# Transposes moved to the end of the step, one unit behind their scores

### What does this kernel compute?

```python
# q, k, v: 2 batches x 8 heads x 768 x 64; proj 64 x 6
q_bucket = bits(q @ proj > 0); k_bucket = bits(k @ proj > 0)
mask = q_bucket[..., :, None] == k_bucket[..., None, :]
scores = where(mask, (q @ k.T) / sqrt(D), -1e9)
attn = exp(scores - max(scores)); attn /= sum(attn) + 1e-9
x = (attn @ v) as 1536 tokens x 512
h = x @ w_in;  x = (s * relu(h)**2 + b) @ w_out            # 512 -> 2048 -> 512
h = x @ w_in2; out = (h * clip(h + 3, 0, 6) / 6) @ w_out2
```

### What does the change do?

TensorE transposes a unit one step after its scores instead of two (LAG 2 to 1), and does so after the hash or value product of the step instead of before it. VLAG rises by one, so the value parts stay in their steps. ScalarE reads the two halves of the value products at t = 2 and t = 4 instead of t = 3 and t = 5. On VectorE the `pt_lo` of a unit also comes one step sooner, still after the row maximum of the step.

```diff
-LAG = 2
-VLAG = 5
+LAG = 1
+VLAG = 6
...
             for i in range(NU + LAG):
                 h, t = divmod(i, QT)
-                if t == 3 and h:
+                if t == 2 and h:
                     read_products(h - 1, 0)
-                if t == 5 and h:
+                if t == 4 and h and i < NU:
                     read_products(h - 1, 1)
...
-            for i in range(NU + LAG + 1):
+            for i in range(NU + 3):
...
                 if i < NU:
                     row_max(i)
-                if i > LAG:
+                if LAG < i <= NU + LAG:
                     for n in groups_of(i - LAG - 1):
                         turned_low(n)
...
                 if i < NU:
                     scores(i)
                 j = i - LAG
-                if 0 <= j < NU:
-                    for n in groups_of(j):
-                        turn(n)
                 if i in (2, 3):
                     hash_products(1, i - 2)
                 if t == 5 and h + 2 < NH:
...
                 n = j - VLAG
                 if n >= 0 and n % QT < 4:
                     value_products(n // QT, n % QT)
+                if 0 <= j < NU:
+                    for n in groups_of(j):
+                        turn(n)
                 if i == NU + 2:
                     first(1)
```

### Where does the old version spend its time?

One profiled execution on the slowest core, in us unless ns is written; L12 is line 12 of the kernel. 1 busy time (PEld: TensorE's weight loads), 2 busy tenths in 40 slices (PEclk: granted clock), 3 DMA queues, 4 the chain that ended last, 5 costly groups with the idle time before them and its releaser, 6 DMA issues.

```text
span 783.5 us, 10774 instructions
## 1 busy us (share of the span) xinstructions
PE 762.7 (97%) x3744; PEld 649.3 (83%) x3744; DVE 360.2 (46%) x512; ACT 427.2 (55%) x782; POOL 416.5 (53%) x390
## 2 busy tenths in 40 slices
PE   4999999999999999999999999999999999999998
PEld 3898999999988777788888888888888888888886
DVE  4888888888886323342322423232222322232222
ACT  3677787787787444454444544454444444444443
POOL 3355677587565677745454454444544445444451
PEclk9999999999999999999999999999999999999999
DMA  5577769769872363333333434333333443343321
GB/s 152 138 177 180 165 150 206 168 155 202 177 177 61 81 158 89 94 94 96 107 94 94 107 85 105 95 94 107 87 104 94 148 106 84 106 148 95 106 69 54
DMA packets 50197, 94.20 MB, mean 120 GB/s; under 512 B 11064, under 2 KB 13112, under 8 KB 50144
## 3 DMA queue, kind: packets, MB, share of 16 engines
q1 hardware_dynamic: 49984, 93.51, 46.4%
q10 hardware_dynamic: 160, 0.00, 0.0%
HBM read 66.06 MB, written 3.24 MB: 88 GB/s over the span
## 4 chain that ended last, share of the span: by engine, by line
PE 88%; POOL 5%; issue 2%; ACT 1%; DMA 1%; DVE 1%; SPq 1%; ACTq 0%; POOLq 0%; DVEq 0%
PE ring L818 31%; PE out_acc L801 9%; PE ring L842 8%; PE trans L842 8%; PE trans L782 8%; PE trans L840 7%; PE ring L840 7%; PE ring L771 4%; PE ring L770 4%; PE out_acc L752 2%; POOL wi_lo L408 1%; POOL wo_lo L413 1%; DMA y_qk<-lo 1%; DMA proj_raw<-in_proj 1%; POOL lo L343 0%
## 5 line engine op out<-in xcount | busy, mean ns | idle before, releaser
L413 POOL TENSOR_TENSOR wo_lo<-w_raw,wo_hi 128x512 fp32r<-128x512 f32 x96 | 124.6, 1298 | 256.7 <-ACT wo_hi L547 256.7
L818 PE MATMUL ring<-x_hi,wi_hi 128*128 128x512 f32 x384 | 150.4, 392 | 2.6 <-POOL wi_lo L408 2.4
L818 PE MATMUL ring<-x_hi,wi_lo 128*128 128x512 f32 x384 | 149.5, 389 | 0.0
L818 PE MATMUL ring<-x_lo,wi_hi 128*128 128x512 f32 x384 | 149.5, 389 | 0.0
L554 ACT ACTIVATE act_raw<-ring 128x512 f32<-128x512 f32 x96 | 57.4, 598 | 139.8 <-PE ring L818 139.8
L408 POOL TENSOR_TENSOR wi_lo<-w_raw,wi_hi 128x512 fp32r<-128x512 f32 x96 | 127.4, 1327 | 4.5 <-ACT wi_hi L541 4.5
L511 ACT ACTIVATE probs<-ring,neg_max 128x768 f32<-128x768 f32 x96 | 86.8, 904 | 59.7 <-DVE neg_max L639 59.5
L639 DVE TENSOR_REDUCE neg_max<-ring 128x1 f32<-128x768 f32 x96 | 91.7, 955 | 37.5 <-PE ring L771 36.0
L698 DVE SCALAR_TENSOR_TENSOR act_raw<-act_raw,s_col 128x512 f32<-128x512 f32 x48 | 43.6, 909 | 140.1 <-ACT act_raw L554 140.1
L701 DVE SCALAR_TENSOR_TENSOR act_raw<-act_raw,ring 128x512 f32<-128x512 f32 x48 | 33.0, 688 | 156.3 <-ACT act_raw L554 156.3
L649 DVE TENSOR_TENSOR pt_lo<-trans,pt_hi 128x512 fp32r<-128x512 f32 x144 | 93.9, 680 | 3.6 <-ACT pt_hi L519 3.6
(11 more groups left out here) (95 smaller groups left out, 1321.8 us busy)
## 6 DMA issues: line engine op xcount, KB each, us to landing
w_raw<-in_w_in SPq DMA_DIRECT2D x96, 256.0 KB, 2.8
w_raw<-in_w_out SPq DMA_DIRECT2D x96, 256.0 KB, 2.6
raw<-in_qk SPq DMA_DIRECT2D x16, 384.0 KB, 3.6
y_qk<-lo SPq DMA_DIRECT2D x32, 192.0 KB, 5.1
inv_rows<-inv_dram SPq DMA_DIRECT2D x16, 384.0 KB, 5.1
x_qk<-hi SPq DMA_DIRECT2D x31, 192.0 KB, 4.2
y_qk<-hi SPq DMA_DIRECT2D x30, 192.0 KB, 4.8
v_raw<-in_v SPq DMA_DIRECT2D x16, 192.0 KB, 3.8
```

The costliest lines, as they stand in the source:

```text
L413: g.tensor_tensor(wo_lo[u % 2][:], w_raw[:, (2 * u + 1) % RW], words(wo_hi[u % 2][:]), ALU.subtract).then_inc(wo_lo_done, 1)
L818: m = mm(hid[u % 2], a[u % 2][:, w], c[:, x], start=n == 0, stop=n == 3 * KT - 1)
```

### What were the times without the change?

| | |
|---|---|
| time, median of 3 runs | 785.26 us (785.01 to 785.28) |
| profiled execution: its time, its span | 785.28 us, 783.5 us |
| TensorE busy over the span | 762.7 us (97%) |
| VectorE, ScalarE, GpSimd busy | 360.2, 427.2, 416.5 us |
| 100 to 200 us: TensorE, VectorE, ScalarE, GpSimd busy | 99.17, 84.08, 77.86, 73.69 us |
| same transposes of two heads in a row | 161.51 and 176.12 us |
| granted TensorE clock | 1.00 throughout |

### What was expected?

TensorE, almost never idle in attention, was taken to wait for VectorE's hash bits: 1.45 + 0.27 - 0.65 = 1.07 us for each of 14 heads, 15 us, taken as 13; forecast 798 us, range 789 to 804.

### Did it help?

New time over old: 1.0066, so slower.

The changed kernel takes 790.53 us (median of 6 runs, 789.8 to 791.98), the kernel before 785.4 us beside it. The ratio is 1.0066, 95% interval 1.0053 to 1.0079: 5.1 us slower. The profiled execution has a span of 788.1 us (before 783.5). The first matmul of the feed-forward nets (L818) starts at 251.57 instead of 246.91 us, so the whole 4.7 us was lost in the attention stage. (TensorE's last value product starts at 257.53 us before and at 262.19 us after; what of that stage comes later is GpSimd's.)

The account below looks back on a forecast made before the run.

Parts of the forecast that it names:

- the second `pt_lo` ahead of the first hash bits: VectorE, after unit 5's score maximum: two pt_lo (1.28 us) instead of one (0.68) delay the bits; TensorE waits about 1.45 us.
- TensorE's two waits: Per head after the change: about 1.45 us at the first hash product, about 0.27 us in the step after the second.
- In the next step 0.27 us are still lost.: Step after the second hash product: one pt_lo fewer before the second bits, so the 0.65 us loss falls to about 0.27.
- the 0.65 us a head: Step after the second hash product, kernel before: transposes and value product wait about 0.65 us for VectorE; subtracted from the loss.
- two smaller things: Value product no longer following transposes, and ScalarE reading the first half before TensorE needs the bank: 15 us taken as 13.
- a head less its pieces: Attention head of 14.6 us on TensorE, pieces at full rate adding up to 14.0; the rest, about 0.65 us, is waiting.
- ScalarE's first read: ScalarE reads the first half of the value products before TensorE needs the bank; one of two reasons for 13, not 15.
- my first expectations for the new place and for the lag by themselves: Forecasts before those runs: new place about 793 us, or 785 without loss; lag 785 to 787, 789 or above 792.

### Why the direction was right and the size was not

The prediction was 798 us (789 to 804) for a measured 790.5: slower, as forecast, but by 5.1 us and not by 12.6. Two steps of it failed. It put the loss down to the second `pt_lo` ahead of the first hash bits; with that `pt_lo` moved behind the bits the kernel still took 790.5 us. And it put TensorE's two waits at 1.45 and 0.27 us a head, the first by adding up the lengths of VectorE's records, where 1.25 and nothing were measured. In 14 heads that is 6.6 of the 7.5 us between forecast and measurement.

**The main cause.** From the scores of a head's unit 5 to value part 0 two steps later, VectorE has seven operations (two row maxima, three `pt_lo`, two hash bits), and TensorE waits for the hash bits among them. The change takes two of five groups of transposes out of this stretch, 0.87 us by the chain, and leaves VectorE's seven operations in it. Those need 4.78 us back to back; before, VectorE waited about 0.24 us for TensorE among them, and that is all that could be saved. The stretch only shrank from 5.28 to 5.05 us, while the rest of the head, where TensorE does those transposes now, grew from 9.35 to 10.04. Net 0.46 us a head, 5.6 us in twelve heads. What shows it: taking one `pt_lo` out of the stretch, with everything else of the change kept, cut the stretch to 4.46 us, left the rest at 10.03, and the kernel took 781.9 us instead of 790.5. That the rest grew because of the moved transposes is read off the order of the instructions; no run moved these two groups alone with the shorter lag and the earlier reads kept.

**"The second `pt_lo` ahead of the first hash bits costs 1.45 us."** This was the step to the whole loss. The wait is real and in the forecast place: the hash product at t = 0 starts 1.25 us late. But it is where VectorE's seven operations hold TensorE up, not what makes the stretch long. With one of the two `pt_lo` moved behind the bits the wait fell from 1.10 to 0.50, 0.42 appeared ahead of the value product, and the time stayed at 790.5. With a `pt_lo` taken out of the stretch the wait was still about 0.5 in most heads, and the time fell to 781.9. With only one `pt_lo` ahead of the bits because the lag was left at two, the kernel even took 798.1.

**The size of that wait.** The prediction added the lengths of the records: from the start of the maximum to the hash product 3.09 us (172.21 to 175.3). It took 2.87 (176.82 to 179.69). VectorE's operations that wait for nothing start 0.07 to 0.09 us before the record of the one in front ends: the hash bits last from 178.89 to 179.55 by their record, the next maximum starts at 179.48. The Trainium skill has a sentence on this in "VectorE: DVE Perf Modes", section "The DRAIN you can't avoid": a next operation that is not held starts earlier. This trace fits it, with those 0.07 us, but doesn't show which operations are held.

**"In the next step 0.27 us are still lost."** None is: the value product starts 0.17 us after the last score matmul, TensorE's plain rhythm. The prediction gives no working for the 0.27, but lengths of records added up come near it: maximum, `pt_lo` and second hash bits are 0.94 + 0.67 + 0.66 = 2.27 us by their records, and from the end of the first bits (179.55) to the end of the second (181.60) it took 2.05, 0.22 less and just in time. This term alone is 14 x 0.27 = 3.8 us of the miss.

**What comes back.** The prediction gave back the 0.65 us a head that the step after the second hash product lost before, and 2 us in all for two smaller things. The 0.65 is right: 0.16 us ahead of the transposes at 176.12 and 0.50 ahead of the value product at 177.49, which could have started at 176.99. (The prediction's other way to it, a head less its pieces, is loose: with 0.18 us a score matmul the pieces add up to 14.1 and not to 14.0; with 0.175 it is 14.0.) One of the smaller things was named wrongly. The prediction says that ScalarE's first read frees the bank in time, but value part 2 didn't wait for that one before: it starts at 170.15, right behind four transposes from 169.79. About 0.16 us were lost at the first hash product, which starts at 173.00, after ScalarE's second read has ended at 172.85. So the sum should have been 1.25 + 0 - 0.65 - 0.16 = 0.44 us, against 0.46 measured. Times 14 that is 6.2 us; the two ends of the stage, which the prediction had not treated, make it 4.7 by the start of the feed-forward nets.

**The three parts of the change depend on each other.** Alone, the new place took 821.9 us (TensorE waits 0.82 us twice a head for ScalarE to read the value products) and the shorter lag 823.1 us (ScalarE waits 2.56 us to overwrite `pt_hi`, and the transposes wait for the exponential). New place and earlier reads together took 798.1, new place and shorter lag 817.9, all three 790.5. So, with the transposes last and the shorter lag, ScalarE's earlier reads, which the prediction mentions in half a sentence, are worth 27.4 us of what the other two would cost. The prediction could do without knowing this because the change makes them all at once; my first expectations for the new place and for the lag by themselves could not, and missed by 29 and by 36 us or more.

**Reading the busy share.** TensorE's 99.17 us of 100 hid about 0.8 us of waiting a head. The Trainium skill, "Perfetto Trace Analysis", section "Identifying the Most-Contended Engine", says that the matmul busy share is not a good measure of how close a kernel is to the roofline. This case agrees: the share fell by 7 points in that window where a head became 3% longer. The reason that the page gives, that pipelined instructions look smaller, is not the one seen here, where records with a wait in them are drawn long. The prediction read start times instead, and the direction came out right.

### What carries over to other kernels?

When one engine waits for another once a period, count the work of both between two fixed points of the period and compare the sums; here moving an operation about inside the stretch only moved the wait (790.5 us both times), and moving one of the slower engine's operations out of it shortened the stretch (781.9 us). Work of the waiting engine that fills such a stretch costs little there: before moving it, ask where it will be paid for. And test a change of several parts whole as well as in parts, since each part may need another one to be worth anything.

### What did the runs show of the hardware?

VectorE's records add up to more than the time they take: maximum, two `pt_lo` and bits by their records 0.96 + 1.28 + 0.66 = 2.90 us, by their starts 2.66 (176.82 to 179.48). From head 2 to head 14 of the kernels before and after, each of these operations that had nothing to wait for started 0.07 to 0.09 us before the record in front of it ended. In a chain of several such operations the start times are what should be added.

From the end of the hash bits' record to the start of the hash product that waited for them it was 0.14 us (179.55 to 179.69). To the start of a value product that waited for them it was 0.26 (151.89 to 152.15, in the run with one `pt_lo` behind the first bits).
